# Linear attention and two MLPs: the state taken every 64 positions, six levels in seven visits, and a w3 block ahead of everything

## The chip, the cores and the metric

One core of a Trainium2 chip. The metric is the device time of one execution in microseconds; before the change it is 900.45 us, the median of three runs (899.01 to 901.05).

## The reference

Three parts in a row. First a linear attention with a decay, for 4 batches, 8 heads, 768 positions and a head dimension of 48; its output, 3072 tokens by 384 features, goes through a leaky MLP and then through a gated one whose last two matrices follow each other with nothing between them:

```python
for t in range(S):
    state = alpha[:, :, t, :, None] * state + np.einsum('bhd,bhe->bhde', k[:, :, t], v[:, :, t])
    y[:, :, t] = np.einsum('bhd,bhde->bhe', q[:, :, t], state)
...
h = x @ w_in
g = np.maximum(h, 0.0) + alpha * np.minimum(h, 0.0)
x = g @ w_out
...
a = x @ w1
b = x @ w2
h = a * b @ w3
return h @ w_out
```

`w_in` is 384 x 2048, `w1` and `w2` 384 x 1024, `w3` 1024 x 1024, the last `w_out` 1024 x 384. All is fp32.

## The kernel before, in words

**Attention.** The work is cut into 12 units (4 batches by 3 thirds of 256 positions). A unit holds 8 heads as 4 pairs, the two heads of a pair in partitions 0 to 47 and 64 to 111, and 2 chunks of 128 positions, so a row of q, of k or of the decay is 1024 wide. Inside a chunk the causal product is built by levels: at level l the sequence is cut in blocks of 2^l, and each right block meets its left one. `score_product(u, l)` (lines 498 to 526) multiplies q of the right blocks by k of the left blocks, 16 matmuls on 64 x 64 tiles of TensorE (two records each in the trace, since the operands are fp32); VectorE copies the scores through a mask of zeros and ones (L738, `masks_sb`), and `scores_v(u, l)` (L546) adds scores times v to the two y banks. Meanwhile q is multiplied by the decay of its block on VectorE (L728), the left blocks of k on POOL (L867), the right blocks are copied on ScalarE (L934), and POOL multiplies neighbouring decays for the next level (L878). There are 7 levels; the scores of the last one need no mask and are copied by ScalarE (L956). After them, k is transposed (L558), copied (L960) and multiplied with v (`k_v_product`, L568, 128 rows deep), which gives the state's increment of each chunk. VectorE decays and adds (L747, L756, L760, L762), and `q_state` (L584) adds q times state to y. The last unit of a batch does this for its first chunk alone (`carries`).

**Visits.** A unit is worked through in 8 visits, k = 0 to 7. Visit k issues, on every engine, level k of unit u, the products with v of the level before, and in k = 0 and 1 the state of unit u - 1. Each engine runs its own program; semaphores count the steps. `W3_AT`, `W_IN_AT` and `SLOTS` are written by hand and say what stands between visits.

**Early stage.** The first 18 visits (`EARLY`) are padded with `w3_product`: w3 times the last w_out, 64 products of 128 x 128 by 128 x 384 in 8 blocks (L616; in the trace w_out2's tile is `w_out_sb`, w3's `w_sb`), 53 of them between visits and 11 behind the last. Their results are copied by ScalarE (L1000) and stored. ScalarE and VectorE also split w_in, x and w_out into a high part in fp32r and a low remainder, so that a product takes three fp32r passes (L265, L266, L267).

**Tile loop.** Six tiles of 512 tokens, 16 steps f each. A step is an `h_block` (9 matmuls of 512 columns, x times w_in), then an `acc_block` of step f - 2 (9 more, g times w_out). VectorE turns h into g in two operations (`leaky`, L807, L809), ScalarE casts it (L1010), POOL takes the remainder (L912). The first block waits for x_lo and for all eight w3 blocks' copies, since w3 and h share bank 3. In the first five tiles 16 visits stand at given half steps (`SLOTS`: an even number is behind the h block, an odd one behind the acc block). In the sixth, weights of the second MLP are loaded and split.

**Second MLP.** Six tiles, 8 steps of `ab_block` (18 matmuls) and `out_block` (9), which waits for ab_hi and ab_lo; ScalarE copies the three output banks, SP stores them.

**The queue.** All DMAs are issued by SP, in the one order that `sp_program` writes out (lines 293 to 493), and each waits for the buffer it overwrites, holding up what is behind it:

```python
sp.dma_start(kb_sb[0:ROWS, 0, :], kb[0, :, 0:WIDTH]).then_inc(s_k0, 16)
load_q(0)
sp.dma_start(kb_sb[0:ROWS, 1, :], kb[0, :, WIDTH:2 * WIDTH]).then_inc(s_kb, 16)
...
load_v_low(0)
...
load_w3(0)
```

`move_last_pair(u)` is six small DMAs that bring the last pair of heads of unit u into `x_new`; then ScalarE casts x (L973) and VectorE takes the remainder (L768).

## Time and profile before

| | before |
|---|---|
| device time, median of 3 | 900.45 us |
| profiled execution, device time | 901.44 us |
| its span, first to last instruction | 899.6 us |
| mean granted TensorE clock | 0.996 |
| TensorE busy | 876.4 us (97%) |
| VectorE, ScalarE, POOL busy | 408.6, 264.4, 300.3 us |
| DMA | 73.30 MB, mean 81 GB/s |

TensorE's busy time is that of its matmul records; they are pipelined, and a record of 0.39 us starts 0.23 us behind the one before. The granted clock is the share of 2.4 GHz that the throttle let through. A chain of waits follows the last instruction back to what released it.

### The profile page before, as it was taken

To read this page: it belongs to the slowest core of one execution; us is meant where nothing else is said; L and a number is where in the kernel's file an instruction comes from. 1 tells how busy PE (TensorE), PEld (TensorE's weight loads), DVE (VectorE), ACT (ScalarE), POOL (GpSimd) and SP (SyncE) were. 2 spreads that over 40 slices of the span, in tenths; PEclk is the share of its full clock that TensorE was granted. 3 is DMA by queue.
4 is the path that set the end of the run, shared out by engine and by line. 5 is a ranking of instruction groups with operands and counts; after the bars stand their busy time and mean duration, and the time that the engine had idled before them with its cause. 6 is when DMAs were issued, how large, how long until landed. Compare 5 with 4: busy or idle time off the path is not lost.

```text
span 899.6 us, 21517 instructions
## 1 busy us (share of the span) xinstructions
PE 876.4 (97%) x9312; PEld 697.9 (78%) x9312; DVE 408.6 (45%) x546; ACT 264.4 (29%) x461; POOL 300.3 (33%) x296
## 2 busy tenths in 40 slices
PE   3999999999999999999999999999999999999998
PEld 3665777877777877777778778887888888888886
DVE  3355666565566556565555535533222222223121
ACT  2334333323322333223223224222232222222212
POOL 5443565556554655465546323320000000000000
PEclk9999999999999999999999999999999999999999
DMA  9686233323122322232221014210100102020000
GB/s 312 205 270 222 93 118 94 114 96 112 58 70 93 116 63 65 93 111 64 64 93 51 2 40 125 86 45 27 36 35 2 70 1 70 1 71 1 36 0 36
DMA packets 26223, 73.30 MB, mean 81 GB/s; under 512 B 3937, under 2 KB 7713, under 8 KB 24897
## 3 DMA queue, kind: packets, MB, share of 16 engines
q1 hardware_dynamic: 26128, 71.92, 25.0%
q8 instruction: 74, 1.21, 0.6%
q14 instruction: 21, 0.16, 0.1%
HBM read 59.72 MB, written 11.01 MB: 79 GB/s over the span
## 4 chain that ended last, share of the span: by engine, by line
PE 92%; DVE 3%; issue 2%; DMA 1%; SPq 1%; ACT 1%; DVEq 0%; ACTq 0%
PE bank L265 15%; PE bank L266 14%; PE bank L267 14%; PE more_score_banks L265 8%; PE more_score_banks L266 7%; PE more_score_banks L267 7%; PE score_banks L524 5%; PE bank L546 4%; PE bank L616 4%; PE score_banks L267 4%; PE score_banks L265 4%; PE score_banks L266 4%; DVE q L728 1%; PE bank L584 1%; PE score_banks L558 1%
## 5 line engine op out<-in xcount | busy, mean ns | idle before, releaser
L912 POOL TENSOR_TENSOR g_lo<-g,g_hi 128x512 fp32r<-128x512 f32 x96 | 125.5, 1307 | 183.3 <-ACT g_hi L1010 183.2
L1010 ACT CAST g_hi<-g 128x512 fp32r<-128x512 f32 x96 | 59.6, 621 | 315.6 <-DVE g L809 315.6
L807 DVE TENSOR_SCALAR g<-bank,alpha_sb 128x512 f32<-128x512 f32 x96 | 72.0, 750 | 160.9 <-PE bank L267 160.7
L867 POOL TENSOR_TENSOR k_decayed<-k_decayed,products 112x512 f32<-112x512 f32 x72 | 95.6, 1328 | 95.4 <-PE score_banks L524 85.8
L265 PE MATMUL bank<-x_hi,w_in_hi 128*128 128x512 f32 x288 | 118.6, 412 | 2.3 <-DVE x_lo L768 1.8
L848 DVE TENSOR_TENSOR ab<-a_sb,bank 128x512 f32<-128x512 f32 x48 | 33.0, 688 | 186.6 <-PE bank L267 126.6
L266 PE MATMUL bank<-x_lo,w_in_hi 128*128 128x512 f32 x288 | 113.3, 393 | 0.0
L267 PE MATMUL bank<-x_hi,w_in_lo 128*128 128x512 f32 x288 | 112.7, 391 | 0.0
L728 DVE TENSOR_TENSOR q<-q,products 112x512 f32<-112x512 f32 x72 | 81.6, 1134 | 51.7 <-PE score_banks L524 44.4
L265 PE MATMUL more_score_banks<-g_hi,w_out_hi 128*128 128x512 f32 x192 | 78.9, 411 | 0.0
L266 PE MATMUL more_score_banks<-g_lo,w_out_hi 128*128 128x512 f32 x192 | 75.2, 392 | 0.0
L267 PE MATMUL more_score_banks<-g_hi,w_out_lo 128*128 128x512 f32 x192 | 75.0, 390 | 0.0
L265 PEld LDWEIGHTS bank<-x_hi,w_in_hi 128*128 128x128 f32 x288 | 54.3, 189 | 17.9 <-issue 3.4
L809 DVE SCALAR_TENSOR_TENSOR g<-bank,g 128x512 f32<-128x512 f32 x96 | 66.4, 691 | 3.3
L267 PEld LDWEIGHTS bank<-x_hi,w_in_lo 128*128 128x128 f32 x288 | 54.3, 189 | 12.3
L266 PEld LDWEIGHTS bank<-x_lo,w_in_hi 128*128 128x128 f32 x288 | 54.4, 189 | 9.8
L1079 ACT CAST ab_hi<-ab 128x512 fp32r<-128x512 f32 x48 | 29.8, 622 | 104.6 <-DVE ab L848 104.6
L934 ACT COPY k_decayed<-k_decayed 112x512 f32<-112x512 f32 x72 | 45.7, 635 | 50.3 <-PE score_banks L524 33.3
L1075 ACT COPY a_sb<-score_banks 128x512 f32<-128x512 f32 x48 | 28.3, 589 | 108.8 <-PE score_banks L267 108.8
L524 PEld LDWEIGHTS score_banks<-q,k_decayed 48*64 48x64 f32 x2112 | 38.3, 136 | 25.5 <-issue 20.3
L265 PE MATMUL score_banks<-x_hi,wc_hi 128*128 128x512 f32 x144 | 56.0, 389 | 0.0
L266 PE MATMUL score_banks<-x_lo,wc_hi 128*128 128x512 f32 x144 | 56.0, 389 | 0.0
(95 smaller groups left out, 1586.8 us busy)
## 6 DMA issues: line engine op xcount, KB each, us to landing
k_and_decay<-k_and_decay_columns SPq DMA_DIRECT2D x11, 896.0 KB
v_sets_sb<-v_sets SPq DMA_DIRECT2D x12, 768.0 KB, 5.6
v_sets_sb<-v_sets SPq DMA_DIRECT2D x12, 576.0 KB, 3.8
q<-q_columns SPq DMA_DIRECT2D x12, 448.0 KB, 4.8
v_rows_sb<-v_rows SPq DMA_DIRECT2D x12, 384.0 KB, 3.3
first_mlp_out<-x_out SPq DMA_DIRECT2D x18, 256.0 KB, 2.2
x_lo<-first_mlp_out SPq DMA_DIRECT2D x6, 768.0 KB, 4.8
out<-out_sb SPq DMA_DIRECT2D x18, 256.0 KB, 2.2
```

Source lines behind the costliest of these rows:

```text
L265: pe.matmul(o, w[0], x[0], start=first, stop=False)
L266: pe.matmul(o, w[0], x[1], start=False, stop=False)
L267: return pe.matmul(o, w[1], x[0], start=False, stop=last)
L524: mm = pe.matmul(banks[HALF * par:HALF * (par + 1), h, HALF * c2:HALF * (c2 + 1)], kk, halves(l, qb[u % 2][lane(h), cols(j)], 1), start=Tr ...
L546: mm = pe.matmul(halves(l, y_bank[par][lane(h ^ par), cols(c2)], 1), vsets[steps, l, h, c2, :], score_tile(l)[steps, h, c2, :], start=(l = ...
L728: dve.tensor_tensor(x, x, f, ALU.mult).then_inc(s_qu, 1)
L807: dve.tensor_scalar(t, h_bank[:, :], 0.0, alpha_sb[:, f:f + 1], ALU.min, ALU.mult).then_inc(s_neg, 1)
L809: dve.scalar_tensor_tensor(t, h_bank[:, :], 0.0, t, ALU.max, ALU.add).then_inc(s_g, 1)
L867: pool.tensor_tensor(dst, src, f.unsqueeze(3).to_broadcast(list(src.shape)), ALU.mult).then_inc(s_ku, 1)
L912: pool.tensor_tensor(g_lo[n % RING][:, :], g[n % 2][:, :], g_hi[n % RING][:, :].bitcast(F32), ALU.subtract).then_inc(s_glo, 1)
L934: act.copy(dst, src).then_inc(s_kr, 1)
L1010: act.copy(g_hi[n % RING][:, :], g[n % 2][:, :]).then_inc(s_ghi, 1)
```

## The change

The state is now taken every 64 positions: each chunk of 128 has two parts (`SUBS` = 4 in a unit). The level that joined the two halves of a chunk falls away, so there are 6 levels, all masked, and 7 visits to a unit. `k_v_product` is split by chunk, each over 64 rows of k for both parts; the state goes through four steps (three for a unit that does not carry it on), each one multiply and one add on VectorE; `q_state` is done four times, with 64 columns. Three score tiles instead of two are zeroed and used in turn. The visits' contents shift: the first product with v is in visit 3, the second chunk's k-v in visit 1, the last q-state in visit 2.

TensorE starts with all eight products of w3 block 0, and the two halves of w_out2 and block 0 of w3 head SP's queue, ahead of the first k, q and decay. SP's order behind that is new as well. w_in comes in 8 pieces of 768 columns. The early stage has 17 visits; 46 further products stand between them and 10 behind. The tile loop has 14 visits a tile, one behind each of the first 14 h blocks. The splits of the first two w_out pieces move into tile 0, the split of x from f = 8 to f = 9. The very last out block takes its products with ab_hi ahead of the wait for ab_lo.

```diff
-LEVELS = 7
-MASKED = LEVELS - 1
+SUBS = CHUNKS * 2
+LEVELS = 6
 VISITS = LEVELS + 1
+SCORES = 3
...
-STAGE = 1024
+STAGE = 768
...
-EARLY = 2 * VISITS + 2
-W3_AT = [0, 0, 0, 2] + [4, 4, 4, 3] * 3 + [3, 3]
-W_IN_AT = {8: 0, 10: 1, 12: 2, 14: 3, 16: 4, 17: 5}
-SLOTS = [0, 1, 3, 5, 7, 9, 10, 12, 14, 16, 18, 19, 21, 23, 25, 26]
-SPLIT_AT = (8, 14)
+EARLY = 2 * VISITS + 3
+W3_FIRST = F2
+W3_AT = [2, 2, 3, 3] + [2, 3, 3, 3] * 3 + [3]
+W_IN_AT = {6: 0, 7: 1, 8: 2, 10: 3, 11: 4, 12: 5, 13: 6, 14: 7}
+SLOTS = list(range(0, 4 * VISITS, 2))
+SPLIT_AT = (9, 14)
...
-    return sum(4 if carries(n) else 2 for n in range(u))
+    return sum(2 * SUBS if carries(n) else 2 * SUBS - 2 for n in range(u))
...
+        def state_before(u, c):
+            if c == SUBS:
+                return state_in[(u + 1) % 2]
+            return state_mid[c - 1] if c else state_in[u % 2]
...
+            w2_flat = w_out2_sb[:, :, :].rearrange("p a b -> p (a b)")
+            sp.dma_start(w2_flat[:, 0:F2 // 2 * DM], w_out2[:, 0:F2 // 2 * DM]).then_inc(s_w2[0], 16)
+            load_w3(0)
+            sp.dma_start(w2_flat[:, F2 // 2 * DM:], w_out2[:, F2 // 2 * DM:]).then_inc(s_w2[1], 16)
             sp.dma_start(kb_sb[0:ROWS, 0, :], kb[0, :, 0:WIDTH]).then_inc(s_k0, 16)
             load_q(0)
             sp.dma_start(kb_sb[0:ROWS, 1, :], kb[0, :, WIDTH:2 * WIDTH]).then_inc(s_kb, 16)
             sp.dma_start(masks_sb[:, :, :].rearrange("p a b -> p (a b)"), masks).then_inc(s_masks, 16)
+            load_w3(1)
...
             load_kb(1)
+            load_w3(2)
...
             load_w_in(2)
+            load_kb(2)
+            load_w_in(3)
             load_v_rows(1)
-            load_kb(2)
+            store_wp(1)
+            load_w_in(4)
+            load_w3(5)
...
             load_w_out(0)
+            load_w_out(1)
+            load_kb(3)
             load_v_rows(2)
-            load_w_out(1)
             move_last_pair(1)
+            load_q(3)
             store_wp(5)
...
+                u = 2 * i + 2
+                if i:
+                    store_x2(i - 1)
+                load_v_low(u + 1)
+                load_v_high(u + 1)
+                if i == 0:
+                    load_w_out(4)
...
-                if l == 1 and u:
+                if l == 2 and u:
                     pe.wait_ge(s_st, state_steps(u))
...
-        def k_v_product(pe, u):
-            pe.wait_ge(s_vrow, 16 * (u + 1))
-            for c in range(CHUNKS if carries(u) else 1):
-                pe.wait_ge(s_kt, transposed(u) + c + 1)
-                for a in range(PAIRS):
-                    for h in range(2):
-                        mm = pe.matmul(sc[lane(h), c, KV + HD * a:KV + HD * (a + 1)], ktr[:, c, a, lane(h)],
-                                       vs[:, h, block_of(a, c), :], start=True, stop=True)
+        def k_v_product(pe, u, c):
+            if c == 0:
+                pe.wait_ge(s_vrow, 16 * (u + 1))
+                pe.wait_ge(s_kt, 2 * u + 2)
+            else:
+                pe.wait_ge(s_st, state_steps(u) + 4)
+                if u + 1 < UNITS:
+                    pe.wait_ge(s_mask, LEVELS * (u + 1) + 1)
+            for a in range(PAIRS):
+                for n in range(2):
+                    for part in range(2 if c == 0 or carries(u) else 1):
+                        h = part ^ n
+                        steps = slice(HALF * part, HALF * (part + 1))
+                        mm = pe.matmul(sc[lane(h), part, KV + HD * a:KV + HD * (a + 1)], ktr[steps, c, a, lane(h)],
+                                       vs[steps, h, block_of(a, c), :], start=True, stop=True)
             mm.then_inc(s_ktv, 1)
...
+                pe.wait_ge(s_st, state_steps(u) + 2 * c)
+            held = state_before(u, c)
+            half = slice(HALF * (c % 2), HALF * (c % 2 + 1))
...
-                        mm = pe.matmul(y_bank[par][lane(h ^ par), cols(2 * a2 + c)], held[lane(h), 2 * a2 + par, :],
-                                       qb[u % 2][lane(h), cols(block_of(2 * a2 + par, c))],
+                        mm = pe.matmul(y_bank[par][lane(h ^ par), cols(2 * a2 + c // 2)][:, half],
+                                       held[lane(h), 2 * a2 + par, :],
+                                       qb[u % 2][lane(h), cols(block_of(2 * a2 + par, c // 2))][:, half],
...
-            if k == 0 and u:
-                k_v_product(pe, u - 1)
-            if k == 1 and u:
-                q_state(pe, u - 1, 1)
+            if k < 2 and u:
+                k_v_product(pe, u - 1, k)
+            if k == 2 and u:
+                q_state(pe, u - 1, 3)
             if k < LEVELS and u < UNITS:
                 score_product(pe, u, k)
             if k == 0 and u:
                 q_state(pe, u - 1, 0)
-            if k == 2:
+            if k == 1 and u:
+                q_state(pe, u - 1, 1)
+                q_state(pe, u - 1, 2)
+            if k == 3:
                 scores_v(pe, u, 0)
-            if k >= 2:
-                scores_v(pe, u, k - 1)
-            if k == LEVELS:
+                scores_v(pe, u, 1)
+            if k == 4:
+                scores_v(pe, u, 2)
+            if k == 5:
+                scores_v(pe, u, 3)
+                scores_v(pe, u, 4)
+            if k == 6:
+                scores_v(pe, u, 5)
                 k_transposes(pe, u)
...
+            def last_out_block(f):
+                hi, lo = [w[:, f, :] for w in (wo_hi, wo_lo)]
+                x_h, x_l = ab_hi[f % 2][:, :], ab_lo[f % 2][:, :]
+                part = [slice(P * m, P * (m + 1)) for m in range(DK)]
+                for m in range(DK - 1):
+                    pe.matmul(acc_bank[m], hi[:, part[m]], x_h, start=False, stop=False)
+                    pe.matmul(acc_bank[m], lo[:, part[m]], x_h, start=False, stop=False)
+                pe.wait_ge(s_ablo, TILES * F2)
+                for m in range(DK - 1):
+                    pe.matmul(acc_bank[m], hi[:, part[m]], x_l, start=False, stop=True).then_inc(s_fin, 1)
+                three_passes(pe, acc_bank[DK - 1], [hi[:, part[DK - 1]], lo[:, part[DK - 1]]], [x_h, x_l], False, True)\
+                    .then_inc(s_fin, 1)
...
+            for n in range(W3_FIRST):
+                w3_product(*divmod(n, F2))
+            done = W3_FIRST
...
+        def decayed_state(dve, u, c):
+
+            new, old = [state_before(u, n)[0:ROWS, :, :].rearrange("p (a b) d -> p a b d", b=2) for n in (c + 1, c)]
+            decay = chunk_prod[u % 2][0:ROWS, :, c // 2, :, c % 2].unsqueeze(3).to_broadcast(list(old.shape))
+            dve.tensor_tensor(new, old, decay, ALU.mult).then_inc(s_st, 1)
+
+        def state_steps_dve(dve, u, c):
+
+            n = state_steps(u) + 2 * c
+            if c:
+                dve.wait_ge(s_st, n)
+                decayed_state(dve, u, c)
+            dve.wait_ge(s_st, n + 1)
+            new = state_before(u, c + 1)[0:ROWS, :, :]
+            k_v = sc[0:ROWS, c % 2, KV:KV + PAIRS * HD].rearrange("p (a d) -> p a d", a=PAIRS)
+            dve.tensor_tensor(new, new, k_v, ALU.add).then_inc(s_st, 1)
...
+            if k < 2 and u:
+                dve.wait_ge(s_ktv, 2 * (u - 1) + k + 1)
+                for c in (2 * k, 2 * k + 1):
+                    if c < SUBS - 1 or carries(u - 1):
+                        state_steps_dve(dve, u - 1, c)
...
-                    if i == 0 and f % 2 == 0 and 2 <= f // 2 + 1 < OUT_CHUNKS:
-                        split_w_out(f // 2 + 1)
+                    if i == 0 and (f == 1 or f % 2 == 0 and f != 2):
+                        split_w_out((f + 1) // 2)
...
+                for r in {LEVELS - 1: [0], LEVELS: [1, 2]}.get(k, []):
+                    pool.wait_ge(s_pv, LEVELS * u + LEVELS - SCORES + r + 1)
+                    pool.memset(scores[r][:, :, :, :].rearrange("p a b c -> p (a b c)"), 0.0).then_inc(s_zero, 1)
...
-            if k == 1 and u:
+            if k == 2 and u:
...
-            if k == LEVELS - 1:
-                act.wait_ge(s_rect, LEVELS * (u + 1))
+            if k == LEVELS:
```

## Rows read from the trace of the kernel before

**Rows 1.** The page, busy time of each engine, share of the span and instructions.

```profile
PE 876.4 (97%) x9312; PEld 697.9 (78%) x9312; DVE 408.6 (45%) x546; ACT 264.4 (29%) x461; POOL 300.3 (33%) x296
```

**Rows 2.** Waits of TensorE: who for whom, us in total, times, longest.

```profile
PE score_banks L524 <- DMA q<-q_columns: 6.9, 1, 6.9
...
PE bank L265 <- DVE x_lo L768: 1.8, 1, 1.8
...
PE more_score_banks L265 <- DVE ab_lo L852: 1.0, 2, 0.6
```

**Rows 3.** Windows: stretch, its us, busy us by engine (PE first), granted clock, DMA, GB/s.

```profile
0.00:20.00 20.00, 6.41 (x220) 5.92 (x220) 7.71 (x10) 4.92 (x6) 11.61 (x16) 1.00 0.92 320
20.00:24.00 4.00, 3.84 (x44) 2.08 (x48) 0.00 (x0) 0.00 (x0) 0.00 (x0) 0.58 1.00 251
86.08:100.48 14.40, 12.09 (x251) 9.73 (x252) 7.15 (x10) 3.63 (x6) 6.16 (x7) 0.88 0.47 158
```

**Rows 4.** The chain of waits, first 40 us: start us, us, what.

```profile
1.65 6.80 DMA k_and_decay<-k_and_decay_columns
...
20.48 2.65 PE bank L616 x4
...
24.64 2.78 PE bank L616 x8
...
35.97 0.92 PE score_banks L558 x8
...
38.84 0.85 PE score_banks L568 x32
```

**Rows 5.** Timeline, SP's queue: start us, us, engine, line, operation.

```profile
4.35 0.50 SPq L403 DMA_DIRECT2D w_out_sb<-w_out  x1
```

**Rows 6.** DMA issues around 4.35 us: KB each, us to landing.

```profile
w_out_sb<-w_out SPq DMA_DIRECT2D x1, 768.0 KB, 10.9
```

**Rows 7.** Timeline of TensorE around one visit in the tile loop.

```profile
270.36 0.39 PE L267 MATMUL bank<-g_hi,w_out_lo 128*128 128x512 f32 x1
270.68 0.69 PE L524 MATMUL score_banks<-q,k_decayed 48*64 48x64 f32 x32
271.19 0.63 PE L546 MATMUL bank<-scores,v_sets_sb 64*48 64x64 f32 x32
271.75 0.50 PE L265 MATMUL bank<-x_hi,w_in_hi 128*128 128x512 f32 x1
272.08 0.39 PE L266 MATMUL bank<-x_lo,w_in_hi 128*128 128x512 f32 x1
272.32 0.39 PE L267 MATMUL bank<-x_hi,w_in_lo 128*128 128x512 f32 x1
```

**Rows 8.** Timeline of TensorE, a q-state and the score product behind it.

```profile
342.88 0.65 PE L584 MATMUL bank<-q,state_mid 48*48 48x128 f32 x16
343.35 0.65 PE L524 MATMUL score_banks<-q,k_decayed 48*64 48x64 f32 x32
```

**Rows 9.** Timeline at the end of the early stage: w3, and the moves.

```profile
74.95 9.30 PE L616 MATMUL bank<-w_out_sb,w_sb 128*128 128x384 f32 x28
...
79.19 3.69 SPq L370 DMA_DIRECT2D x_new<-y_last_pair  x6
```

**Rows 10.** Groups of instructions of VectorE, shapes apart: busy, mean ns, idle before.

```profile
L728 DVE TENSOR_TENSOR q<-q,products 112x512 f32<-112x512 f32 x72 | 81.6, 1134 | 51.7 <-PE score_banks L524 44.4 <-PE more_score_banks L524 7.3
...
L809 DVE SCALAR_TENSOR_TENSOR g<-bank,g 128x512 f32<-128x512 f32 x96 | 66.4, 691 | 3.3
...
L738 DVE COPY_PREDICATED scores<-masks_sb,score_banks 128x512 f32<-128x512 uint8 x66 | 48.5, 735 | 0.0
...
L760 DVE TENSOR_TENSOR state_in<-state_mid,chunk_products 112x192 f32<-112x192 f32 x8 | 5.3, 664 | 0.3
...
L762 DVE TENSOR_TENSOR state_in<-state_in,score_banks 112x192 f32<-112x192 f32 x8 | 2.8, 354 | 0.3
```

**Rows 11.** Timeline, the longest of VectorE's q updates.

```profile
386.79 3.58 DVE L728 TENSOR_TENSOR q<-q,k_and_decay 112x512 f32<-112x512 f32 x1
```

More of the change, by code:

```diff
@@ new lines, in sp_program @@
+                if i:
[4 more added lines that the diff above has]
+                    load_w_out(4)
+                if u + 2 < UNITS:
+                    load_kb(u + 2)
+                load_v_rows(u + 1)
+                move_last_pair(u)
+                if u + 2 < UNITS:
+                    load_q(u + 2)
+                for b in range(2, NB):
+                    if THIRDS * b - 2 in (u, u + 1):
+                        load_first(b)
@@ L472, in sp_program @@
+                if i == 0:
+                    load_w_out(5)
+                    load_w_out(6)
+                if u + 2 < UNITS:
+                    load_v_low(u + 2)
+                if i == 0:
+                    load_w_out(7)
+                if u + 2 < UNITS:
+                    load_v_high(u + 2)
+                    load_kb(u + 3)
+                    load_v_rows(u + 2)
+                move_last_pair(u + 1)
+                if u + 2 < UNITS:
+                    load_q(u + 3)
                 if i == 0:
@@ L1029, in act_program @@
             k_right(act, 0, 0)
-            made = copied = 0
+            made, copied = W3_FIRST, 0
             for s in range(EARLY):
@@ L1155 @@
     row, col = np.arange(P)[:, None] % HALF, np.arange(HALF)[None, :]
-    masks = np.stack([row >> level == col >> level for level in range(MASKED)], axis=1)
+    masks = np.stack([row >> level == col >> level for level in range(LEVELS)], axis=1)
     arrays = {
```

155 lines of the change are left out of this document (44 added, 111 removed).

## The prediction

> **What bounds the kernel now.** I read the page's head first. TensorE is busy 876.4 of 899.6 us [rows 1], so time can go in two ways only: TensorE work taken out, or its 23 us of idle and its low-clock stretches closed. The waits of TensorE [rows 2] say where it stands idle: 6.9 us at the start for the first load of q, 1.8 us for x_lo ahead of the first MLP, 1.0 us for ab_lo at the end of the second. The windows [rows 3] show that the idle is all early: TensorE is busy 6.41 of the first 20 us, and 12.09 of the 14.40 us that open the tile loop, at a mean granted clock of 0.88. Behind that, no wait of note.
>
> **Change, part 1: the head of the queue.** SP's queue now begins with w_out2's first half, w3 block 0 and w_out2's second half (768, 512, 768 KB), and only then the first k, q and decay (448 KB each). Before, q lands at 6.9, where the first score product starts [rows 2], and decay at 1.65+6.80 = 8.45 [rows 4]: 448 KB of 112 rows take 1.51 us, so the flow began at about 3.9. From 8.45 to 15.25 (w_out2's second half, issued at 4.35, lands 10.9 us later [rows 5, 6]) come the masks, v low and the three loads of this block, 2864 KB: 421 KB/us. In the new order this gives w_out2 (half) 5.7, w3(0) 6.9, w_out2 8.8, k 10.3, q 11.8, decay 13.3, w3(1) 14.6. TensorE starts at 6.9 as before, but with eight products (two records each) that need no other engine. At the first w3 products of before, from 20.48 on, a record took 2.65/4 = 0.66 us, at a mean granted clock of 0.58, 1.2 GHz for the most part [rows 3, 4]; four us later 2.78/8 = 0.347, at 2.4 GHz. TensorE had stood idle before, as it will at the start. So three products at 1.33 and five at 0.695: 7.5 us, end 14.5 with the pauses. By then q and decay are in, so visit 0 starts at 14.5 with no wait.
>
> From there TensorE's work up to the first h block (17 visits, 56 products), [rows 4, 7, 8]: 56 x 0.695 = 38.9; 15 score products at 0.51 = 7.7; 12 products with v at 0.56 = 6.7; two transposes of a unit at 0.92 = 1.8; two k-v at 0.85 = 1.7; two q-state at 1.04 (part 2) = 2.1. Sum 59. Waits that I put on top: 1.2 us in visits 1 to 4, where the k chain on POOL (L867, then the products) sets the pace and w3(2), now behind the 896 KB of k(1), lands near 23; 2.3 us at the two state visits (part 3); 0.6 us until ScalarE has copied the last w3 block, since bank 3 is h_bank. End: 14.5 + 59 + 1.2 + 2.3 + 0.6 = 77.6. Before, the first h matmul starts at 86.1: the last records of w3 start at 74.95 and run 9.3 us, then x_lo is waited for 1.8 us [rows 2, 9]. The x chain (the moves from 79.19, 3.69 us [rows 9], landing, two splits) had been late because SP's move_last_pair(1) stood behind load_w_out(1), which waits for the last w_in split. Now it stands behind load_kb(3) and load_v_rows(2), which are released in visits 14 and 15, and after visit 16 there are 3 + 10 products, 9 us, to cover about 8 us of chain. **Part 1: -8.5 us.** The w_in pieces (8 x 768 columns for 6 x 1024) are the same sum; w3(4) to w3(7) and the stores between them come behind more waits of SP, but I find each landing 3 us or more ahead of its use. That cover gone, each us late is a us. The w_out splits 0 and 1 go into tile 0, under matmuls.
>
> **Part 2: one level less, in the tile loop.** A visit there costs 272.08 - 270.36 less two dense pitches of 0.24 = 1.25 us: score product 0.51, product with v 0.56 and 0.18 for going to small tiles and back [rows 7]. Visits 18 to 97 become 17 to 86: 80 to 70. Score products 68 to 57: -5.6. Products with v 70 to 60: -5.6. Ten switches: -1.8. Against that: q-state is 4 x 64 columns for 2 x 128. It took 0.47 us for one [rows 8]; a 64-column group of the same count is half a score product, 0.26: 1.04 for 0.94, ten units, +1.0. A record has a fixed part: 32 records in 0.51 us on four tiles are 64 ns for each four, where 64 columns at two cycles (384 in 0.347 us) are 53. That is 11 ns, and it is in the 0.26. The Trainium skill (TensorEngine Tiling (Array Packing), Instruction Overhead) speaks against splitting: about 60 cycles on each matmul. By that, 25 ns for 11, the split would cost 0.2 for 0.1 a unit, an estimated 1 us more in all. I go by the row.
>
> k-v: 16 matmuls over 64 rows for 8 over 128, but on four tiles instead of two, so a unit that carries its state stays at 0.85 [rows 4]. Bounds: 0.85 if they pair up, 1.7 if row halves do not overlap; the score products are nearest and do overlap, so 0.85. The four units that do not carry took half; now chunk 1 is done too, 8 matmuls on one row half: +0.42 each, +1.7. Their transposes become 8 for 4: +0.46 each, +1.8 [rows 4]. **Part 2: -8.5 us** (+8.5 more at the upper bound of k-v). ScalarE loses the copy of the last level's scores, POOL gains a third memset; neither is waited for, as long as a visit has a whole f step (5.3 us).
>
> **Part 3: visit spacing and VectorE.** Visits now come one per f, never two in a row. At the loop's start, where no acc block pads them, two visits came at once; that window lost 2.3 us idle and 12% of 14.4 us by the clock, 4.0 in all [rows 3]. Now f = 0 still puts leaky, q, mask and a w_out split on VectorE, some 4.5 us [rows 10] with the split's 1.2, against 3.7 of TensorE's, so I keep 1.2 us of loss: **-2.8 us.** The new wait is here: `k_v_product(1)` waits for four state steps, `q_state(3)` for six, and the level-2 score product for all eight. In visit k = 1 VectorE runs leaky (2 x 0.7), q 1.13, mask 0.74, then twice 0.66 and 0.35 [rows 10]: 5.3 us, against an f step with this visit of 5.7. TensorE and everything behind it (h, leaky, g) would stand for 0.15 to 0.3 us in the 6 carrying units of the loop, and once for about 1.2 us in each of the two early state visits, where the step is only 3 us. **+1.3 us** in the loop.
>
> **Part 4: the end.** The last out block does its ab_hi products ahead of the wait, which hides the longest ab_lo wait, 0.6 us [rows 2], but finishes m = 0 and 1 later, so that ScalarE's copies queue and give back 0.3: **-0.3 us.**
>
> **Sum**: -8.5 - 8.5 - 2.8 + 1.3 - 0.3 = -18.8 us. The profiled execution took 901.4 us (span 899.6 and 1.8 around it), so 882.6; it lies 1.0 above the median of 900.45. About 881.5 as a median.
>
> **Rivals.**
> 1. *The new waits cost nothing, and the head runs free*: POOL's ops per visit leave gaps, w3(2) is in time, switching costs the whole of what a visit exceeds its matmuls. Then 3.5 early and 1.3 later come off, and 1 to 2 in tile 0: 875. For it: no wait in the loop before. Chance 0.22.
> 2. *The attention chain, not TensorE, sets the early stage.* Starting at 14.5 instead of 6.9 then moves everything by that: part 1 gives nothing, 890. Against it: before, the chain of waits runs over TensorE's own records from 20.5 us on [rows 4], with nothing of another engine for 50 us. Chance 0.12.
> 3. *VectorE starves behind POOL, and the kernel gets slower.* The q update at 386.79 took 3.58 us [rows 11], where the mean of q's other levels is 1.13 [rows 10]: the timeline has POOL on three ops back to back beside it. The change puts three such two-input multiplies in a row where one stood, each on the way to a wait of TensorE. At 2.4 us over each time, a unit could lose up to 7 us less 0.4 of slack. It decides from 1.9 us lost per unit (18.8 over 10); at 3 us per unit the time is about 911. Against it: a mean of 0.66 for the one such multiply of today [rows 10]. The Trainium skill (SBUF — State Buffer, Who interferes with whom) makes the pair shared by the two engines an exclusive lock for a whole instruction; by this the trace agrees. Chance 0.02.
> 4. *Row halves of k-v do not overlap, or SP's new order brings w3 or x late by a few us.* 889. Chance 0.06.
>
> **Numbers.** The forecast as worked out has 0.58. Faster by over 0.2% (about what a measurement of this kernel can tell from no change) 0.97, within 0.2% 0.01, slower 0.02. Range 872 to 889: it takes in rival 1, most of 4 and the bounds of parts 1 to 3.
>
> **What would show it.** Right: first TensorE record a w3 product near 7 us, low clock for its first 4 us or so; small idle until about 25; first h matmul near 78; k-v at 0.85 a unit in four-tile pairs; one visit per f; waits of TensorE on VectorE's state ops well under 0.5 us. The time from the first h matmul to the end shorter by 10 us. Wrong: w3 waited for after 30 us, the two-input multiplies over 1.5 us, or the first h matmul behind 84.

## The result, and the profile after

The changed kernel takes 891.73 us in the median of 6 runs (891.28 to 895.66), beside 900.75 of the kernel before on the same chip: a ratio of 0.9906 [0.9882, 0.993]. It is faster by 0.9%, about half of what was predicted, and 2.7 us above the range. Its profiled execution took 891.58 us, with a span of 889.7.

The page after: busy time of each engine, to be held against [rows 1].

```profile
PE 863.4 (97%) x9328; PEld 689.1 (77%) x9328; DVE 421.4 (47%) x584; ACT 249.9 (28%) x443; POOL 288.7 (32%) x284
```

TensorE's work fell by 13.0 us, the span by 9.9: some idle is new. The waits of TensorE in the whole span, against [rows 2]:

```profile
PE bank L641 <- DMA w_sb<-w3t: 7.0, 1, 7.0
PE bank L552 <- DVE scores L794: 4.9, 1, 4.9
PE bank L552 <- issue: 2.9, 1, 2.9
PE bank L600 <- DVE state_mid L773: 2.3, 2, 1.8
PE score_banks L581 <- DVE state_mid L773: 2.0, 2, 1.8
PE bank L265 <- DVE g L855: 1.1, 1, 1.1
PE score_banks L533 <- DVE state_in L773: 1.1, 2, 0.5
PE bank L265 <- issue: 0.6, 1, 0.6
PE more_score_banks L265 <- DVE ab_lo L896: 0.4, 1, 0.4
```

All but the wait for g and that for ab_lo lie ahead of the first h matmul. TensorE's timeline says when (start us, us, engine, line, operation, and in brackets the idle before it):

```profile
22.25 1.06 PE L552 MATMUL bank<-scores,v_sets_sb 64*48 64x64 f32 x61
26.26 0.31 PE L552 MATMUL bank<-scores,v_sets_sb 64*48 64x64 f32 x3 [2.94 <-issue]
...
65.59 0.77 PE L552 MATMUL bank<-scores,v_sets_sb 64*48 64x64 f32 x32 [4.86 <-DVE scores L794]
...
75.21 0.65 PE L600 MATMUL bank<-q,state_mid 48*48 48x64 f32 x32
75.79 2.20 PE L641 MATMUL bank<-w_out_sb,w_sb 128*128 128x384 f32 x6
79.76 0.44 PE L600 MATMUL bank<-q,state_mid 48*48 48x64 f32 x16 [1.76 <-DVE state_mid L773]
80.74 0.69 PE L533 MATMUL score_banks<-q,k_decayed 48*64 48x64 f32 x32 [0.54 <-DVE state_in L773]
81.37 8.65 PE L641 MATMUL bank<-w_out_sb,w_sb 128*128 128x384 f32 x26
90.63 0.47 PE L265 MATMUL bank<-x_hi,w_in_hi 128*128 128x512 f32 x1 [0.61 <-issue]
```

The first h matmul starts at 90.63, where 77.6 was predicted and before it was 86.08. So the early stage got 4.6 us longer instead of 8.5 shorter. From there to the end it is 889.7 - 90.6 = 799.1 us for 899.6 - 86.1 = 813.5: 14.4 shorter, where parts 2 to 4 had said 10.3. Both halves of the forecast were off, the early one by 13.0 us.

The windows (columns as in [rows 3]) show the start, a stretch behind the longest wait, and the opening of the tile loop up to the first acc block:

```profile
0.00:20.00 20.00, 12.86 (x121) 7.39 (x122) 4.76 (x7) 4.06 (x5) 7.33 (x12) 1.00 0.94 314
...
65.59:69.50 3.91, 3.91 (x43) 3.14 (x44) 1.05 (x2) 1.96 (x4) 1.31 (x1) 0.56 0.98 337
90.63:102.84 12.21, 11.02 (x284) 8.69 (x284) 8.82 (x12) 3.76 (x6) 5.79 (x7) 1.00 0.16 51
```

TensorE is busy 12.86 of the first 20 us for 6.41: the new head does there what it was to do. The opening takes 12.2 us for 14.4, at full clock for 0.88.

What ended the wait at 65.59 is in the chain of waits (start us, us, what):

```profile
53.90 0.58 SPq L306
...
54.52 0.43 SPq L338
...
54.99 0.44 SPq L328
...
55.47 5.68 DMA w_w_out<-wp_stage
...
61.23 0.07 ACT wp_stage L1040
...
61.61 0.84 ACT w_in_hi L1017
62.48 0.80 DVE w_in_lo L820
63.27 0.08 issue
63.35 0.65 DVE x_lo L814
64.00 0.22 issue
64.22 0.68 DVE q L785
64.90 0.63 DVE scores L794
```

Read it upwards. TensorE wants scores; VectorE made them late, since its in-order program had a w_in split first (then a split of x and q's update); that split waited for ScalarE's w_in_hi; ScalarE stood in front of its copy of w3 block 4 until the store of block 2 had left one of two stage buffers; and SP had issued that store at 55.47 only, behind the six moves of `move_last_pair(0)`, q(2), a w_in piece and the first rows. None of these has anything to do with scores.

### The profile page after: what moved, and what is told of

Same layout as the page of the kernel before. It is cut to its first block, busy times and chain, and to the rows that moved or that the text cites. A ratio compares the mean times of both kernels' runs of the same rounds, so it can differ in the third digit from the quotient of the medians.

```text
span 889.7 us, 21505 instructions
## 1 busy us (share of the span) xinstructions
PE 863.4 (97%) x9328; PEld 689.1 (77%) x9328; DVE 421.4 (47%) x584; ACT 249.9 (28%) x443; POOL 288.7 (32%) x284
## 4 chain that ended last, share of the span: by engine, by line
PE 90%; DVE 3%; DMA 2%; issue 2%; ACT 1%; SPq 1%; ACTq 0%; DVEq 0%
PE bank L265 14%; PE bank L266 14%; PE bank L267 14%; PE more_score_banks L265 8%; PE more_score_banks L266 7%; PE more_score_banks L267 7%; PE score_banks L533 4%; PE score_banks L265 4%; PE score_banks L267 4%; PE score_banks L266 4%; PE bank L552 3%; PE bank L641 3%; DMA w_w_out<-wp_stage 1%; PE score_banks L581 1%; PE score_banks L564 1%
## 5 line engine op out<-in xcount | busy, mean ns | idle before, releaser
L265 PE MATMUL bank<-x_hi,w_in_hi 128*128 128x512 f32 x288 | 113.1, 393 | 1.9 <-DVE g L855 1.1
L911 POOL TENSOR_TENSOR k_decayed<-k_decayed,products 112x512 f32<-112x512 f32 x60 | 71.4, 1191 | 112.7 <-PE score_banks L533 108.4
L265 PE MATMUL more_score_banks<-g_hi,w_out_hi 128*128 128x512 f32 x192 | 82.5, 430 | 0.0
L785 DVE TENSOR_TENSOR q<-q,products 112x512 f32<-112x512 f32 x60 | 61.6, 1027 | 12.2 <-PE score_banks L533 7.8
L267 PE MATMUL score_banks<-x_hi,wc_lo 128*128 128x512 f32 x144 | 56.0, 389 | 0.0
L265 PE MATMUL bank<-x_hi,wc_hi 128*128 128x512 f32 x144 | 56.0, 389 | 0.0
```

The lines of the kernel that those rows point to most:

```text
L265: pe.matmul(o, w[0], x[0], start=first, stop=False)
L267: return pe.matmul(o, w[1], x[0], start=False, stop=last)
L785: dve.tensor_tensor(x, x, f, ALU.mult).then_inc(s_qu, 1)
L911: pool.tensor_tensor(dst, src, f.unsqueeze(3).to_broadcast(list(src.shape)), ALU.mult).then_inc(s_ku, 1)
```

## The experiments

Each median is that of 4 to 6 runs; the kernel before stood at 901.0 to 902.0 beside the experiments and at 900.75 beside the changed kernel. The ratio is to the kernel before on the same chip. e1 to e4, e5 to e8, e9 to e11 and e12 with e13 ran on one chip each, so across these groups the ratios are what to compare. "First h" is the start of the first h matmul in the profiled execution, "rest" from there to the end of the span. A profiled execution is not always a typical one: in e1, e4, e7 and e11 it took 890.25, 890.05, 891.63 and 896.44 us, 1.9 to 3.4 above the median.

| kernel | median us | ratio, interval | first h | rest |
|---|---|---|---|---|
| changed | 891.73 | 0.9906 [0.9882, 0.9930] | 90.6 | 799.1 |
| e1 four stores | 887.58 | 0.9844 [0.9812, 0.9877] | 88.3 | 800.1 |
| e2 store order | 891.29 | 0.9885 [0.9852, 0.9918] | 87.5 | 800.4 |
| e3 levels alone | 889.60 | 0.9859 [0.9824, 0.9894] | 88.6 | 799.6 |
| e4 w_in splits | 888.14 | 0.9843 [0.9808, 0.9878] | 89.0 | 799.3 |
| e5 quiet queue | 888.41 | 0.9863 [0.9848, 0.9878] | 86.1 | 800.1 |
| e6 moves first | 887.47 | 0.9858 [0.9838, 0.9879] | 85.9 | 799.1 |
| e7 fill | 888.20 | 0.9860 [0.9837, 0.9883] | 87.3 | 802.4 |
| e8 old head | 890.10 | 0.9881 [0.9866, 0.9896] | 89.7 | 800.0 |
| e9 quiet, w3 ahead | 884.54 | 0.9807 [0.9790, 0.9823] | 82.8 | 800.0 |
| e10 quiet and fill | 886.65 | 0.9840 [0.9818, 0.9862] | 80.4 | 803.2 |
| e11 quiet alone | 893.58 | 0.9909 [0.9888, 0.9930] | 94.3 | 800.2 |
| e12 second pause | 882.29 | 0.9787 [0.9765, 0.9809] | 81.2 | 799.2 |
| e13 w_in moved | 887.64 | 0.9834 [0.9817, 0.9851] | 85.6 | 800.1 |

### The stores: e1, e2, e11

e1 gives ScalarE four stage buffers for the w3 copies:

```diff
+WPS = 4
...
-                if m >= 2:
-                    act.wait_ge(s_wps[m % 2], 16 * (m // 2))
-                act.copy(wp_stage[m % 2][:, :], wp_bank[m % 2][:, 0:DM]).then_inc(s_wpc, 1)
+                if m >= WPS:
+                    act.wait_ge(s_wps[m % WPS], 16 * (m // WPS))
+                act.copy(wp_stage[m % WPS][:, :], wp_bank[m % 2][:, 0:DM]).then_inc(s_wpc, 1)
```

> The changed kernel with four buffers for the w3 x w_out results on their way to DRAM in place of two. Theory A (ScalarE stood 5.3 us at 55.9 to 61.2 and 1.9 us at 72.6 to 74.5 for a store of w3's result that SP issues late, and w_in's split, q's update, the mask and TensorE stood behind it; 4.9 us of idle and a stretch at 1.2 GHz followed): those two waits of ScalarE are gone, TensorE's 4.9 us wait for the mask too, the first h matmul comes at 83 to 85 for 90.6, and the time is 884 to 886. Theory B (VectorE's own work in the early visits sets the pace, ScalarE's wait was beside it): the idle comes back at the same visits as waits for q, mask or state, h at 88 or later, time 889 to 892. Theory C (SP's order holds w_in itself back): ScalarE waits for w_in pieces in place of the store, h at 86 to 88.

e2 leaves two buffers and issues `store_wp(2)` ahead of the moves:

```diff
+            store_wp(2)
             move_last_pair(0)
             load_q(2)
             load_w_in(5)
             load_first(1)
-            store_wp(2)
```

> The changed kernel with one line moved in SP's program: the store of w3 block 2 goes ahead of the six moves of unit 0's last pair, q(2), w_in(5) and the first rows, in place of behind them. Theory A: the store is issued at about 51 for 55.5 and lands near 55, so ScalarE waits 0 to 1 us for it at visit 11, most of the 4.9 us idle goes, the second wait (72.6 to 74.5) stays; h at 85 to 87, time 886 to 888. Theory B: no change beyond 1 us.

With four buffers no copy waits for a store any more, TensorE's wait for scores is 1.4 us for 4.9, and the median falls by 4.2, with intervals that do not overlap. In the profiled execution only 2.3 us show at the first h matmul: TensorE's idle ahead of it fell by 3.8 us (20.9 to 17.1), but its busy time rose by 1.6 (69.7 to 71.3), for the clock fell behind the standstill at 24 us and six records of w3 took 4.21 us for 2.20. And x_lo was now waited for 1.5 us, since the moves ran beside k(3) and landed 5.9 us after their issue. So theory B had a part. e2's profiled execution is as short as e1's, its median is not distinguishable from the changed kernel's; I rest nothing on it.

e11 is the changed kernel with e9's order of loads (below) alone.

> Edit: the changed kernel itself, with nothing but the reordered queue of e9 (w3(2), w3(3), then the pause, then k(1), q(1), w_in). Asks what the standstill alone cost it. Theory A (its 2.9 us of standstill and the low clock behind it are lost time): 2.5 to 4 us faster than the changed kernel, 888 to 889, the waits for the stores as before. Theory B (the stores' waits set the early stage anyway, so the standstill is covered by them): within 1 us of the changed kernel, 891 to 892.5, with the wait of TensorE for the scores longer than 4.9 us by what the standstill took.

It gave nothing: by the ratios 0.9909 for the changed kernel's 0.9906, though the standstill shrank to 0.2 us. ScalarE now waited for three stores, 4.1, 2.4 and 5.3 us, and the first of these waits hit the state visit (TensorE idle 4.4 us for state_mid there). The wait for scores stayed at 4.8 us; theory B had it longer. So with two buffers what the pause gives is taken back at the stores.

### What the new head is worth: e3, e8

e3 keeps the new levels and undoes the head: k, q and decay first, `W3_FIRST = 0` and `W3_AT` as 0, 0, 0, 2, then 4, 4, 4, 3 three times, then 3.

> The changed kernel with the start of the one before: no w3 block ahead of visit 0, k, q and decay at the head of SP's queue, w3's products spread as before (2, then 4 4 4 3 per four visits). So the state every 64 positions with its visits is there, the head is not. If the new head itself gains what was forecast (TensorE busy from 7 us on), this is slower than the changed kernel by 3 to 7 us: 895 to 899. If the head gains nothing, because the attention chain or the late stores set the early stage, it is the same within 1.5 us. TensorE's in-group standstill near its 220th matmul record should come again, at another time of the clock but at the same place in the program.

e8 is the same on top of four stores and early moves (e6), where nothing of the queue stands in the way.

> Edit: the kernel of e6 with the head of before: k, q and decay first, no product ahead of visit 0, and the padding of before between the visits. With e3 this asks what the new head is worth once stores and moves hold nothing up. Theory A (my prediction's: TensorE's work sets the early stage, so eight products done in the time in which it would stand for q are worth their 5 to 7 us): slower than e6 by 4 us or more, first h matmul at 92 or later. Theory B (the attention chain and then the x chain set it; the head starts the chain 7.6 us late and its products only take padding out of the later visits): first h matmul within 1.5 us of e6's, time 886 to 889.

e3 is no slower than the changed kernel, 2.0 us behind e1. It has two buffers, but in its trace ScalarE waits for no store, so e1 is the kernel to hold it against. e8 is 2.6 us behind e6, between its two theories, with the first h matmul 3.7 us later. The intervals overlap each time: a gain of the head of about 2 us is likely, none is not excluded, and one of 7 or 8 is (e8's upper end is 5.2 us above e6's lower). TensorE's timeline of e3 says why:

```profile
75.92 0.44 PE L600 MATMUL bank<-q,state_mid 48*48 48x64 f32 x16
76.18 0.67 PE L533 MATMUL score_banks<-q,k_decayed 48*64 48x64 f32 x32
76.78 11.23 PE L641 MATMUL bank<-w_out_sb,w_sb 128*128 128x384 f32 x34
88.63 0.47 PE L265 MATMUL bank<-x_hi,w_in_hi 128*128 128x512 f32 x1 [0.61 <-issue]
```

The last q-state comes at 75.9, and in e1 at 76.5, though the attention there began some 7 us later. The head did fill idle time: e3 stands 2.6, 1.8 and 1.2 us in its first three visits, and e1 has no such wait. But of its eight products four come from between the visits, and with fewer products there TensorE waits longer for the others: 4.9 us for state ahead of the first h matmul in e1 and 2.3 in e3, 1.4 for scores and none, 1.5 for x_lo and none. In all TensorE is idle for 17.1 of the first 88.3 us in e1 and 18.1 of 88.6 in e3. The idle time moved. The other four are what the head leaves over: 13 products behind the last q-state for 17.

### Behind the last q-state: e6, e7

e6 is e1 with the moves ahead of two loads:

```diff
+            move_last_pair(1)
             load_kb(3)
             load_v_rows(2)
-            move_last_pair(1)
```

> Edit: the kernel of e1, and SP issues move_last_pair(1) ahead of k(3) and the v rows of unit 2. In e1 the moves landed 5.9 us after their issue, behind those two, and x_lo was waited for 1.5 us. Theory A (the x chain behind the last q-state is what ends the early stage): moves land in about 2.5 us, x_hi 2 to 3 us earlier behind the last q-state, the wait for x_lo is 0 and the first h matmul starts as soon as TensorE's 10 products are through: about 87, in all 886.0 to 887.2. Theory B (TensorE's own work behind the last q-state, 10 products and the copy of the last block, is as long as the chain): first h matmul within 0.5 us of e1's 88.3, time 887.6 as in e1.

The wait for x_lo went and the first h matmul came 2.4 us earlier in the profile, but the last q-state, ahead of all that the edit touches, was already 1.5 us earlier (74.97 for 76.47): e6's execution had no low clock behind the standstill. The median did not move (887.47 for 887.58), so the edit's size stays open. From the last q-state to x_lo it is now 8.4 us, and 13 products with the copy are 9.3. e7 then takes six products from behind the last visit and puts them between the visits, five of them ahead of the last q-state, `W3_AT` as 2, 2, 3, 3, 2, 3, 3, 5, 3, 3, 3, 3, 2, 3, 4, 4, 4.

> Edit: the kernel of e6, and the w3 products between visits are dealt out anew: the two visits that carry unit 0's and unit 1's state (7 and 8, 14 to 16) get 3 to 5 products ahead of them for 2 or 3, so that 52 stand between visits and 4 behind the last for 46 and 10. Theory A (the idle of TensorE at the state visits, 4 to 6 us in the traces, is the attention chain's and can be filled with products taken from behind it): first h matmul 2 to 4 us earlier than in e6, 84 to 85, unless x_lo is waited for (4 products are 2.8 us, the chain is 5 to 8): then the wait for x_lo shows 2 to 4 us and the start of h is set by the last q-state plus that chain, 86 to 87. Time 883.5 to 886. Theory B (each product put ahead of a state visit pushes the chain back by as much, since TensorE's own record is on the chain there): last q-state later by as much as was put ahead, first h matmul at 87 to 89, time within 1 us of e6.

The time is that of e6, as theory B had it, but not for B's reason. The first k-v and the last q-state of e6, then of e7:

```profile
38.91 0.57 PE L583 MATMUL score_banks<-v_rows_sb,k_rows 64*48 64x48 f32 x32
74.97 0.44 PE L602 MATMUL bank<-q,state_mid 48*48 48x64 f32 x16 [0.90 <-DVE state_mid L775]
...
41.68 0.57 PE L583 MATMUL score_banks<-v_rows_sb,k_rows 64*48 64x48 f32 x32
78.28 0.44 PE L602 MATMUL bank<-q,state_mid 48*48 48x64 f32 x16
```

The last q-state came 3.3 us later, but 2.8 of these were there ahead of the first moved product, from a longer standstill (3.5 us for 2.9) and a granted clock of 0.50 behind it. The five products, over 3 us of work, put the last q-state back by 0.5: that is theory A, they fill idle time. Then x_lo was waited for 2.7 us, as A had said too, since the chain from the last q-state to x_lo is as long as before.

### VectorE at the state visits: e4, e13

e4 is e1 with the w_in splits in visits 4, 5 and 9 to 14, none in 6, 7 and 8.

> As e1 (four buffers), and the splits of w_in pieces 0, 1 and 2 stand at visits 4, 5 and 9 in place of 6, 7 and 8, so that none lies in the two visits that step unit 0's state. If the 1.8, 0.5 and 0.5 us for which TensorE waited on the state in visits 8 and 9 come from the splits ahead of q on VectorE, they go or fall under 0.5 in all, and the time is 1.5 to 2.5 us under e1. If they come from the state chain itself being longer than a padded visit (3 us), they stay at 2 us or more and the time is that of e1 within 1.

Waits for state_mid and state_in fell from 5.4 us in e1 to 2.2, but scores were waited for 2.0 us for 1.4, TensorE stood 0.8 and 0.4 us "for issue", and there was no gain. (The granted clock between 20 and 40 us was 0.83 in both.) e13 repeats it where less else is in the way, on e12: splits in visits 8 to 13, 15 and 16, and the moves ahead of both w_out loads, so it changes two things.

> Edit: the kernel of e12, with the splits of w_in moved from visits 6, 7 and 14 to visits 9, 15 and 16 and later ones between, and move_last_pair(1) ahead of both w_out loads (which wait for the last splits). Asks what the 2.4 us are that TensorE still waits for state_mid at visits 8 and 15: in e10's trace VectorE did the low part of w_in and then a q update of 1.76 us just ahead of the state steps. Theory A (my prediction's order on VectorE was right but left out the w_in split of 0.96 us and the longer q update): both waits fall to 0.5 to 1 us each, first h matmul 1 to 2 us earlier, 880.5 to 882.5. Theory B (the wait is the chain itself: score product, mask, two adds and a multiply): the waits fall by under 0.5 us, time as in e12, or a little later if the x chain or the last w_in split is late now.

In e12, on VectorE, the q update of visit 7 follows the w_in split and a POOL product, and TensorE's k-v of visit 8 waits 1.87 us:

```profile
41.30 0.57 PE L585 MATMUL score_banks<-v_rows_sb,k_rows 64*48 64x48 f32 x32 [1.87 <-DVE state_mid L777]
```

In e13 it is 0.18 us, and VectorE's q update takes 0.69 us, where the same one took 1.77 in e12 and 1.76 in the changed kernel:

```profile
37.05 0.69 DVE L789 TENSOR_TENSOR q<-q,k_and_decay 112x512 f32<-112x512 f32 x1 [6.53 <-PE score_banks L537]
```

There POOL's product of k (37.25) starts behind it; in the changed kernel POOL's started at 39.98, 0.1 us ahead of the q update at 40.09, and in e12 0.5 us ahead. The Trainium skill (SBUF — State Buffer, Who interferes with whom) says of the port pair of VectorE and POOL that the order of issue decides who blocks. These rows agree. So the wait is the split plus the q update that it pushes behind POOL, as theory A has it. The time went up all the same, by 5.4 us, against both theories: TensorE stood still "for issue" 2.1, 1.3 and 1.0 us at other places, of the kind of the next section, and waited 1.9 us for scores and 0.9 for a w3 block. How much of this is the splits' and how much the moves' is not shown.

### The standstill: e5, e9, e10, e12

The row at 26.26 above is no wait for anything: TensorE stops behind the 61st of 64 records of one group, after 219 records in all. The kernel before has the same stop after 220 records (its timeline):

```profile
17.11 0.68 PE L546 MATMUL bank<-scores,v_sets_sb 64*48 64x64 f32 x28
20.16 0.32 PE L546 MATMUL bank<-scores,v_sets_sb 64*48 64x64 f32 x4 [2.37 <-issue]
```

e3 and e8, with the old head and the new levels, pass that place (e8 with 0.7 us) and stop after 346, in both for 2.27 us; in e3:

```profile
29.39 0.54 PE L552 MATMUL bank<-scores,v_sets_sb 64*48 64x64 f32 x19 [2.27 <-issue]
```

e13's three stops come after 599, 852 and 1230 records: each lies a multiple of 126 to 127 behind 219. So the place follows the program, in equal pieces.

The DMA view of the changed kernel for 23 to 24 us (queue, kind, packets, MB, share of 16 engines) has a packet of instructions there, the only one between 22 and 26 us:

```profile
q1 hardware_dynamic: 100, 0.34, 101.2%
q8 instruction: 1, 0.02, 7.7%
```

It starts at 23.5, and TensorE goes on at 26.26, 2.8 us later. That distance is 2.3 to 2.8 us for every stop in the middle of a group in the first 90 us of all the kernels, the long and the short; what differs is when the packet starts. In e9 it starts at 21.3, 1.9 us ahead of the place where TensorE would stop. And where the queues empty just then, it starts as they do: in e3 the share of busy DMA engines is 1.04 up to 27.0 and 0.45 in the half us behind, and the packet starts at 26.9.

e5 tests whether it queues behind the bulk: e1 with a pause in SP's queue until ScalarE has done q's right blocks of visit 4.

```diff
-            load_kb(1)
             load_w3(2)
+            sp.wait_ge(s_rect, 5)
+            load_kb(1)
             load_q(1)
```

> Edit: the kernel of e1, and behind w3(2) SP waits until the copies of q's right blocks of visit 4 are done before it issues k(1), q(1), the first w_in pieces and w3(3). So from about 19 us to about 28 us the queues are nearly empty. Theory A (TensorE's standstill of 2.4 to 2.9 us in the middle of a group at 23 to 26 us is a fetch of its next instructions that has to queue behind the bulk transfers): the standstill, then some 220 records in, shrinks below 1 us, and the low clock behind it goes too (about 2 us more); what comes later in the queue is late by up to 8 us, so the first h matmul may still be at 88 to 92. Theory B (the standstill has nothing to do with the other transfers): it stays at 2.3 to 2.9 us although the queues are empty. The time: 885 to 893 either way; the row in the waits decides, not the time.

The standstill was gone altogether. In the windows of e5 the queues are all but empty (last two columns) and TensorE has no gap:

```profile
22.00:24.00 2.00, 2.00 (x98) 1.74 (x98) 1.40 (x3) 0.62 (x1) 1.81 (x2) 1.00 0.00 0
24.00:26.00 2.00, 2.00 (x18) 0.95 (x20) 0.41 (x1) 0.48 (x1) 1.27 (x2) 1.00 0.03 8
```

In those of e6, which has e1's loads there and no pause, TensorE does nothing for two us beside 292 GB/s:

```profile
22.00:24.00 2.00, 1.54 (x94) 1.40 (x94) 1.41 (x3) 0.62 (x1) 1.83 (x3) 1.00 1.00 246
24.00:26.00 2.00, 0.00 (x0) 0.00 (x0) 0.22 (x1) 0.00 (x0) 1.19 (x2) 1.00 1.00 292
```

But w3(3) was now behind the pause and k(1), and was waited for 3.6 us. e9 is e6 with w3(2) and w3(3) ahead of the pause, then k(1), q(1), w_in.

> Edit: the kernel of e6, with the pause of e5 in SP's queue but w3(2) and w3(3) both ahead of it. In e5 the standstill of TensorE was gone, and what it gave was lost again in a wait of 3.6 us for w3(3), which had been issued behind k(1), q(1) and two w_in pieces. Theory A (the fetch of TensorE's instructions behind bulk transfers costs the early stage its 2.4 to 2.9 us and nothing else holds it there): no standstill, no wait for w3, first h matmul 2 to 3 us earlier than in e6, at 83 to 84; time 884 to 885.5. Theory B (the attention chain takes the time back as a wait further on): first h matmul at 85 to 86.5, with waits for scores or state that are longer by as much; time 886.5 to 888.

Theory A: 0.48 us of standstill, only 0.3 us of waiting for w3 behind the first block, first h matmul 3.1 us earlier than in e6 and 2.9 us in the median, with intervals that do not overlap. e10 adds two products ahead of waits, `W3_AT` as 2, 2, 3, 3, 2, 3, 3, 3, 3, 3, 3, 2, 3, 3, 3, 4, 3.

> Edit: the kernel of e9, with 48 products between visits for 46, one more each ahead of the scores' copy that was waited for (behind visit 12), behind visits 8 and 15, one less behind 11, so 8 are left behind the last visit. Theory A (the 0.5 to 1.4 us waits there can be filled from behind the last q-state, where 10 products and a copy, 7.6 us, had followed on 2 us): first h matmul 0.5 to 1.5 us earlier than in e9. Theory B (the last q-state moves back by the 1.4 us put ahead of it, and the x chain of 8.4 us behind it sets h): first h matmul as in e9 or up to 1 us later, with a wait for x_lo.

The first h matmul came 2.4 us earlier still, and the kernel got slower by 2.1 (the intervals just touch, but every run of e10 is above every run of e9). The rest is longer by 3.2 us, and the timeline of e10 shows where: a second standstill, after 1369 records, inside the first visit of the tile loop, beside SP's loads for unit 3.

```profile
83.20 0.85 PE L555 MATMUL bank<-scores,v_sets_sb 64*48 64x64 f32 x46
87.10 0.49 PE L555 MATMUL bank<-scores,v_sets_sb 64*48 64x64 f32 x18 [3.06 <-issue]
```

Its windows behind that have the granted clock (third column from the end) at 0.50, 1.2 GHz:

```profile
86.00:88.00 2.00, 0.90 (x19) 0.75 (x19) 1.21 (x1) 0.17 (x1) 0.60 (x1) 0.91 0.02 6
88.00:90.00 2.00, 2.00 (x6) 1.60 (x5) 0.00 (x0) 0.00 (x0) 0.00 (x0) 0.50 0.64 193
```

e12 pauses SP there too, until POOL's first g_lo:

```diff
             move_last_pair(1)
+            sp.wait_ge(s_glo, 1)
             load_kb(3)
```

> Edit: the kernel of e10, and behind move_last_pair(1) SP waits until POOL has written the first g_lo of the tile loop before it issues k(3), the v rows, q(3) and the last three stores. In e10 the first h matmul came at 80.4, 2.4 us ahead of e9's, but a second standstill of TensorE, 3.1 us in the middle of a group at 84 to 87 and about 2 us of low clock behind it, took that back and more. Theory A (this standstill too is a fetch behind the bulk transfers, which e9 escaped since it came to that point when they had just ended): no standstill over 0.7 us in tile 0, from the first h matmul to the end 800 us or less for e10's 803.2, time 881.5 to 883.5. Theory B (the two standstills have another cause, one that follows the order of the work): it stays near 3 us; 886 to 888.

The rest is 799.2 us again, and the median is 882.29, 9.4 us below the changed kernel and the lowest of all; its interval lies below e10's and overlaps e9's. The same group in its timeline runs through:

```profile
83.95 1.11 PE L556 MATMUL bank<-scores,v_sets_sb 64*48 64x64 f32 x64
```

## Why the prediction missed

**The head itself was right.** First record at 7.0 (predicted 6.9), products 7.58 us (7.5), visit 0 at 14.5 (14.5), and no wait in visits 1 to 4, where I had put 1.2 us.

**Part 1, the early stage: -8.5 predicted, +4.6 measured.** From 14.5 on, 59 us of work and 4.1 of waits were summed. The trace has 62.2 of work and 13.9 of waits. The 9.8 us of waits come apart by the rows above: 4.9 for scores behind the stores, 2.9 of standstill, 3.1 at the state visits (5.4 for 2.3), less the 1.2 of visits 1 to 4. Of the 3.2 us of work 1.7 are clock: 3.91 us at 0.56. Of the other 1.5 two are mis-sized terms. From group to group four records of w3 take 1.49 us (29.71 to 31.20) and six take 2.13 (26.50 to 28.63), so a product is 0.64 and each group 0.21 more; my 0.695 came from groups of four products, and 56 products in 17 groups make 39.4 for 38.9. And a score product with w3 behind it takes 0.63 (80.74 to 81.37) for 0.51, five times. The last 0.4 I did not settle.

- *The step that failed first* is "w3(4) to w3(7) and the stores between them come behind more waits of SP, but I find each landing 3 us or more ahead of its use". I had looked at when w3 blocks are used, and not at who needs a store to have landed: ScalarE does, and w_in's split, VectorE's scores and TensorE stand behind it. e1 showed it (the wait for scores fell from 4.9 to 1.4 us); e11 showed that with it in place a shorter standstill gives nothing.
- *The standstill* was in the trace of before and in none of my terms. I had [rows 3] with 6.41 us busy in the first 20, and put all the rest down to the first load, which is 6.9 of the 13.6 us of idle there. I explained the low clock at 20.48 with the idle at the start; 2.37 us of it lay directly ahead. e5 showed that it goes with the queues quiet, e9 that this is worth about 3 us.
- *The state visits* were mis-sized, 1.2 us each for 5.4 in sum. The order on VectorE was as I wrote it, but I had left out the w_in split of 0.96 us in it, and had taken the q update as 1.13 us, where 1.76 came (shown by e13, where both are out of the way and the first of these waits is 0.18 us for 1.8).
- *The method itself* was the deeper error. I took the early stage as TensorE's work plus small waits. Rival 2, with a chance of 0.12, said that the attention chain sets it and part 1 gives nothing: 890. e3 and e8 bear it out for the most part: eight products done early bought about 2 us. My evidence against it, a chain of waits that ran over TensorE's own records, held for a stage with 53 products of padding between visits; the change itself takes seven of them out.

**Part 2, one level less: -8.5 predicted, too small.** A full tile takes 87.1 us for 89.3 (ScalarE's copies of the acc banks stand at 186.68 and, three tiles on, at 447.92; before at 187.36 and 455.16), -2.2 where parts 2 and 3 made it -1.4. Of the 0.8 the waits for state explain 0.3. The k-v products took 0.40 us a chunk, so the row halves overlap and the term of 0.85 was right (rival 4's first half is out). A q-state of 64 columns with a score product behind it takes 75.92 to 76.18, 0.26 us (e3's rows above), as summed; two with the step back to whole tiles take 75.79 - 75.21 = 0.58. The Trainium skill's 60 cycles for each matmul (TensorEngine Tiling (Array Packing), Instruction Overhead) would make one an estimated 0.285, (0.47 + 4 x 0.025) / 2. The measured 0.26 does not agree with that. My 53 ns for 64 columns did not follow from the 0.347 us that I gave for it, which scales to 58; it does from the 0.32 us a record takes without the 0.21 per group. The other 0.5 us gained per tile is not laid to one term.

**Part 3.** The opening gave -2.2 for -2.8. Of the +1.3 us of state waits little came: the list of waits has none behind the opening. In two units the score product follows the last q-state after 0.44 and 0.42 us for 0.26 (211.36, 298.40), so up to 0.2 us each may be such a wait. Rival 3, VectorE starving behind POOL, did not decide: the longest of the state's multiplies took 1.19 us, 0.5 over the 0.66 of [rows 10], where the rival had 2.4 over on each of three, and no q update took over 1.76.

**Part 4.** The longest wait for ab_lo is 0.4 us for 0.6, in the same direction and too small to tell.

**Net.** 13.0 us missed in the early stage, 4.1 gained more behind it. With the stores, the moves and the two standstills out of the way, e12 comes to 882.3 us, near the 881.5 forecast, but for other reasons: its early stage is still 3.6 us longer than predicted (81.2 for 77.6).

## What to carry to other kernels

Before adding up an engine's work for a stretch, ask of each in-order engine what it stands behind there: here a store of 192 KB, issued late, held a copy and a cast on ScalarE, a split and a mask on VectorE and a product on TensorE, though none of them wanted its data. Filling an engine's idle pays only as far as the filling comes off the end of its own work and no chain of dependences ends there: eight products moved to the front bought 2 us of 7, and in e7 five more cost the chain only 0.5 us and gave nothing, since x_lo was then waited for. And when a fix brings an early stage forward, look at what runs beside it afterwards, since e10 gained 2.4 us and lost 3.2 to a collision that e9 had escaped by luck.

## What the runs showed of the hardware

TensorE stopped in the middle of a group of products, with every operand there, after 219 or 220 matmul records, or some multiple of 126 to 128 later. The long stops, 2.1 to 3.5 us, all came where the DMA queues had been full up to then: after 219 or 220 records in the kernel before, the changed one, e1, e2, e4, e6 and e7, after 346 in e3 and e8, after 852 in e13, after 1369 in e10. With SP's queue paused it was 0 to 0.6 us after 219 (e5, e9 to e13). Not every such place with full queues has a long stop: e3 passes 219 without one, e8 stops there for 0.7 us, e13 for 1.0 and 1.3 at two others, and at most of them there is none. Each stop, long or short, ends 2.3 to 2.8 us behind the start of an instruction packet of 16 KB on queue q8. A fetch of TensorE's instructions that can wait behind bulk transfers fits all of this; when the packet was asked for is not in the records, so that wait itself is inferred.

Behind such a stop the granted clock fell to 0.50 (1.2 GHz) in e1 (stopped for 2.4 us), e4 (2.5), e7 (3.5), e8 (2.3) and e10 (3.1), but not in the changed kernel and e6 (2.9 each), nor in e2 (2.1), e3 (2.3) and e13 (2.1); what decides that stays open. At the very start the column of the granted clock reads 1.00 while the first three w3 records take 2.26 us, 0.75 each, where six later ones take 2.20; a low clock would show as this, and the column does not show it.
